# Moving one-off work between rounds of a fused attention and mixture-of-experts kernel

## The diff under test

In the attention rounds: ScalarE instead of VectorE copies the queries of tiles 1, 2 and 3; the keys of tile 1 are turned and copied in round 1 and not in round 0; the four VectorE instructions of the routing probabilities move from round 5 to round 14; ScalarE's rounding of weights and tokens goes to odd rounds, and that of one part of the second half of weights to round 25; two VectorE subtractions of low parts move by one round; the queue that issues the transfers places the sink values of the first batch before the first weight matrix, not after it, the third value tile and the probabilities. In the products: in the first stage an addition and the low part before it change places on VectorE, and in the stage that opens the last block two ScalarE instructions do.

```diff
--- before.py
+++ after.py
@@ -17,7 +17,7 @@
 TURN_LAG = 1
 VALUE_LAG = 3
 
-QUERIES_BY_ACT = 8
+QUERIES_BY_DVE = range(4, 8)
 MASKED = -8.0e9
 INV_2PI = 0.15915494309189535
 TWO_PI = 6.2831855
@@ -451,6 +451,7 @@
             load_values(1)
             load_keys(4)
             load_queries(4)
+            place_sinks(0)
             load_parts(w1_raw, 0, 0, w1_landed)
             load_parts(w1_raw, 0, 2, w1_landed)
             load_values(2)
@@ -467,8 +468,8 @@
                     load_queries(t + 3)
                 if 3 <= t < T:
                     load_values(t)
-                if t % TPB == 1:
-                    place_sinks(t // TPB)
+                if t == TPB + 1:
+                    place_sinks(1)
                 if t in (9, 10):
                     load_parts(w2_raw, 1, 2 * (t - 9), w2_landed)
             store_inverse(T - 1)
@@ -758,8 +759,10 @@
 
             def copy_queries(t):
                 act.wait_ge(q_turned, t + 1)
-                act.wait_ge(scores_done, PAIRS * (t - 1))
-                nc.scalar.activation(q_t[:, t % 2], turn_bank[:].rearrange("p (k s) -> p k s", k=PAIRS), ACT.Copy)\
+                if t >= 2:
+                    act.wait_ge(scores_done, PAIRS * (t - 1))
+                source = out_bank if t == 1 else turn_bank
+                nc.scalar.activation(q_t[:, t % 2], source[:].rearrange("p (k s) -> p k s", k=PAIRS), ACT.Copy)\
                     .then_inc(q_ready, 1)
 
             def copy_half(source, at, target, after, signal):
@@ -879,17 +882,20 @@
                 if i < ND:
                     exp_head(i, 0)
                     exp_head(i, 1)
+                if i == 1:
+                    copy_queries(1)
                 if 0 <= i - TURN_LAG < ND:
                     copy_own(i - TURN_LAG)
                 if i < ND:
                     exp_head(i, 2)
                     exp_head(i, 3)
-                if i % 2 == 0 and QUERIES_BY_ACT <= i // 2 + 1 < T:
+                if i >= 2 and i % 2 == 0 and i // 2 + 1 < T and i // 2 + 1 not in QUERIES_BY_DVE:
                     copy_queries(i // 2 + 1)
-                if i in (9, 11, 14, 15, 16, 17):
-                    first_hi(*divmod((9, 11, 14, 15, 16, 17).index(i), 3))
-                if i in (18, 20, 23):
-                    tokens_hi(0, (18, 20, 23).index(i))
+
+                if i in (7, 11, 13, 15, 17):
+                    first_hi(*divmod((7, 11, 13, 15, 17).index(i), 3))
+                if i in (19, 21, 23):
+                    tokens_hi(0, (19, 21, 23).index(i))
                 if i == ND:
                     tokens_hi(0, 3)
                     keep_1(0)
@@ -898,6 +904,7 @@
                     tokens_hi(0, 5)
                     keep_2(0)
                     tokens_hi(0, 6)
+                    first_hi(1, 2)
                 if i == ND + 2:
                     second_hi(0, 0)
                     keep_3(0)
@@ -912,8 +919,12 @@
                     second_hi(s, 1)
                     keep_1(a)
                 if is_gated(s):
-                    whole(n)
-                    keep_2(a)
+                    if s == FIRST[3]:
+                        keep_2(a)
+                        whole(n)
+                    else:
+                        whole(n)
+                        keep_2(a)
                     fold(n)
                     cosine(n)
                     keep_3(a)
@@ -1028,10 +1039,8 @@
 
             def copy_queries(t):
                 dve.wait_ge(q_turned, t + 1)
-                if t >= 2:
-                    dve.wait_ge(scores_done, PAIRS * (t - 1))
-                source = out_bank if t == 1 else turn_bank
-                nc.vector.tensor_copy(q_t[:, t % 2], source[:].rearrange("p (k s) -> p k s", k=PAIRS))\
+                dve.wait_ge(scores_done, PAIRS * (t - 1))
+                nc.vector.tensor_copy(q_t[:, t % 2], turn_bank[:].rearrange("p (k s) -> p k s", k=PAIRS))\
                     .then_inc(q_ready, 1)
 
             def copy_sinks(t):
@@ -1088,14 +1097,11 @@
                         merge(j)
                         mask_head(j, 0)
                         mask_head(j, 1)
-                if i == 0:
+                if i == 1:
                     copy_keys(1)
-                elif i == 1:
-                    copy_queries(1)
-                    copy_keys(2)
-                elif i % 2 == 1 and (i + 3) // 2 < T:
+                if i % 2 == 1 and (i + 3) // 2 < T:
                     copy_keys((i + 3) // 2)
-                elif i % 2 == 0 and i // 2 + 1 < QUERIES_BY_ACT:
+                elif i % 2 == 0 and i // 2 + 1 in QUERIES_BY_DVE:
                     copy_queries(i // 2 + 1)
                 if i % 2 == 0 and 0 <= (i - 2) // 2 < T:
                     invert_sums((i - 2) // 2)
@@ -1103,10 +1109,10 @@
                     if later((i - 3) // 2):
                         copy_sinks((i - 3) // 2)
                     copy_inverse((i - 3) // 2)
-                if i == 5:
+                if i == 14:
                     route()
-                if i in (19, 21):
-                    tokens_lo(0, (19, 21).index(i))
+                if i in (20, 22):
+                    tokens_lo(0, (20, 22).index(i))
                 if i == ND:
                     tokens_lo(0, 2)
                     tokens_lo(0, 3)
@@ -1225,8 +1231,12 @@
                     gated_lo(n + 6)
                     gated_lo(n + 7)
                 else:
-                    relu_lo(a, 11)
-                    add_22(a)
+                    if s == 0:
+                        add_22(a)
+                        relu_lo(a, 11)
+                    else:
+                        relu_lo(a, 11)
+                        add_22(a)
                     relu_lo(a, 22)
                     relu_lo(a, 12)
                     add_21(a)
@@ -1474,17 +1484,16 @@
                     scores(2 * i)
                     scores(2 * i + 1)
                 if i == 1:
+                    turn_keys(1)
                     turn_queries(1)
                 if i == ND:
                     pe.wait_ge(masked_ready, NQ)
                     product(0, 1)
                 if 0 <= i - TURN_LAG < ND:
                     turn_weights(i - TURN_LAG)
-                if i == 0:
-                    turn_keys(1)
-                elif i % 2 == 1 and (i + 3) // 2 < T:
+                if i % 2 == 1 and (i + 3) // 2 < T:
                     turn_keys((i + 3) // 2)
-                elif i % 2 == 0 and i // 2 + 1 < T:
+                elif i >= 2 and i % 2 == 0 and i // 2 + 1 < T:
                     turn_queries(i // 2 + 1)
                 if i % 2 == 1 and 0 <= (i - 3) // 2 < T - 1:
                     turn_sinks((i - 3) // 2)
```

## The computation

```python
# q, k, v: (2, 8, 768, 64); n_sink 4, window 128
scores = q @ k.T / sqrt(64)
keep = (key < 4) | ((query - key >= 0) & (query - key < 128))
a = softmax(where(keep, scores, -1e9))
x = (a @ v)                       # to (1536 tokens, 512)

p = domain_probs / (domain_probs.sum(-1, keepdims=True) + 1e-9)   # (1536, 4)
out = 0
for e in range(4):                # w1 (4, 512, 1024), w2 (4, 1024, 512)
    out += p[:, e:e + 1] * (maximum(x @ w1[e], 0) @ w2[e])

h = out @ w_in                    # (512, 2048)
result = (h * cos(h)) @ w_out     # (2048, 512)
```

## Where the time went without the edit

| what | value |
|---|---|
| median of three executions | 843.74 us |
| the profiled execution, its own time | 842.75 us |
| its span in the trace | 841.0 us |
| TensorE busy in the span | 831.9 us (99%) |
| VectorE, ScalarE, GpSimd busy | 456.8, 456.1, 558.1 us |
| from 8 to 20 us: TensorE, VectorE, ScalarE busy | 11.55, 11.49, 9.37 us of 12 |
| from 40 to 60 us: TensorE, VectorE, ScalarE busy | 20.00, 16.52, 17.55 us of 20 |
| from 60 to 80 us: TensorE, VectorE, ScalarE busy | 18.34, 17.09, 17.05 us of 20 |
| from 200 to 700 us: TensorE busy | 500.0 us of 500 |

### Profiler output for the unedited kernel

One profiled execution on the slowest core, in us unless ns is written; L12 is line 12 of the kernel. 1 busy time (PEld: TensorE's weight loads), 2 busy tenths in 40 slices (PEclk: granted clock), 3 DMA queues, 4 the chain that ended last, 5 costly groups with the idle time before them and its releaser, 6 DMA issues.

```text
span 841.0 us, 13631 instructions
## 1 busy us (share of the span) xinstructions
PE 831.9 (99%) x4590; PEld 743.1 (88%) x4590; DVE 456.8 (54%) x942; ACT 456.1 (54%) x981; POOL 558.1 (66%) x424
## 2 busy tenths in 40 slices
PE   8999999999999999999999999999999999999998
PEld 6777988988998998998998998998998998998996
DVE  6888723433433438443443333348757759756755
ACT  6698634433423525523523523536857859867863
POOL 4879996475475878565565565978385399685450
PEclk9999999999999999999999999999999999999999
DMA  9774231221131130231131121121120230520202
GB/s 213 173 184 128 76 120 44 89 94 43 65 101 50 51 100 24 78 101 51 51 101 51 51 101 50 52 100 51 51 101 20 82 101 1 177 100 18 84 1 76
DMA packets 73251, 67.29 MB, mean 80 GB/s; under 512 B 40704, under 2 KB 46944, under 8 KB 73184
## 3 DMA queue, kind: packets, MB, share of 16 engines
q1 hardware_dynamic: 73184, 66.42, 25.2%
HBM read 62.96 MB, written 3.19 MB: 79 GB/s over the span
## 4 chain that ended last, share of the span: by engine, by line
PE 88%; POOL 4%; DVE 3%; issue 2%; SPq 1%; DMA 1%; ACT 1%; ACTq 0%; POOLq 0%
PE scores L1414 11%; PE scores L1418 11%; PE scores L1416 11%; PE scores L1446 10%; PE scores L1444 10%; PE scores L1442 10%; PE bank L1444 5%; PE bank L1446 5%; PE bank L1442 5%; PE bank L1414 3%; PE bank L1416 3%; PE bank L1418 3%; DVE x_lo L1078 1%; POOL weights_t L542 1%; DMA probs_in<-in_moe_domain_probs_dram 1%
## 5 line engine op out<-in xcount | busy, mean ns | idle before, releaser
L621 POOL TENSOR_TENSOR w_lo<-w_raw,w_hi 128x512 fp32r<-128x512 f32 x96 | 129.0, 1353 | 158.4 <-ACT w_hi L780 158.3
L1414 PE MATMUL scores<-x_hi,w_hi 128*128 128x384 f32 x528 | 177.7, 337 | 0.6 <-ACT kept L819 0.3
L1418 PE MATMUL scores<-x_hi,w_lo 128*128 128x384 f32 x528 | 176.7, 335 | 0.0
L1416 PE MATMUL scores<-x_lo,w_hi 128*128 128x384 f32 x528 | 176.6, 334 | 0.0
L628 POOL TENSOR_TENSOR w_lo<-w_raw,w_hi 128x1024 fp32r<-128x1024 f32 x48 | 116.2, 2429 | 65.6 <-ACT w_hi L790 65.6
L790 ACT ACTIVATE w_hi<-w_raw 128x1024 fp32r<-128x1024 f32 x48 | 50.8, 1059 | 191.5 <-PE scores L1446 191.5
L1446 PE MATMUL scores<-w_hi,h_lo 128*128 128x512 f32 x384 | 149.8, 390 | 0.0
L1444 PE MATMUL scores<-w_lo,h_hi 128*128 128x512 f32 x384 | 149.7, 390 | 0.0
L1442 PE MATMUL scores<-w_hi,h_hi 128*128 128x512 f32 x384 | 149.4, 389 | 0.0
L1179 DVE SCALAR_TENSOR_TENSOR acc<-scores,probs,acc 128x512 f32<-128x512 f32 x56 | 41.8, 749 | 116.5 <-PE scores L1446 116.5
L1414 PEld LDWEIGHTS scores<-x_hi,w_hi 128*128 128x128 f32 x528 | 99.1, 188 | 2.5 <-issue 1.7
(11 more groups left out here) (131 smaller groups left out, 1555.2 us busy)
## 6 DMA issues: line engine op xcount, KB each, us to landing
w_raw<-in_moe_w_dram SPq DMA_DIRECT2D x30, 1024.0 KB, 5.0
w_raw<-in_moe_w_in_dram SPq DMA_DIRECT2D x8, 1024.0 KB, 5.0
w_raw<-in_moe_w_out_dram SPq DMA_DIRECT2D x8, 1024.0 KB, 5.1
v_nat<-in_v_dram SPq DMA_DIRECT2D x12, 256.0 KB, 3.6
norm<-routing_dram SPq DMA_DIRECT2D x24, 128.0 KB, 3.2
out_dram<-acc SPq DMA_DIRECT2D x12, 256.0 KB, 4.3
k_nat<-in_k_dram SPq DMA_DIRECT2D x11, 256.0 KB, 3.6
q_nat<-in_q_dram SPq DMA_DIRECT2D x11, 256.0 KB, 3.8
```

The lines of the kernel that those rows point to most:

```text
L621: nc.gpsimd.tensor_tensor(w1_slots(w1_lo, h % 2, part), w1_part(h % 2, part), w1_slots(w1_hi, h % 2, part).bitcast(F32), ALU.subtract)\
L1414: nc.tensor.matmul(target[:, 0:HALF], w1_hi[:, i, slot, d], x_hi[:, n - 1, d], start=first and d == 0, stop=False, skip_group_check=True)
L1416: nc.tensor.matmul(target[:, 0:HALF], w1_hi[:, i, slot, d], x_lo[:, n - 1, d], start=False, stop=False, skip_group_check=True)
L1418: last = nc.tensor.matmul(target[:, 0:HALF], w1_lo[:, i, slot, d], x_hi[:, n - 1, d], start=False, stop=d == 1, skip_group_check=True)
```

## Timing with the edit

About level: a run takes 0.27% less time than it did.

The changed kernel took 840.67 us, the median of eight executions (839.85 to 843.20), and the kernel before 842.95 us beside it: a ratio of 0.9973 with a 95% interval of 0.9961 to 0.9985. The forecast was 840.6 us, which is 3.1 us off the 843.74 us that three executions of the kernel before had given; over its eight executions the gain is 2.3 us.

A forecast was written before the change was run, and what follows sets the result against it. TensorE was taken to bound the kernel, so only its early losses to other engines could be won: 1.4 + 0.5 + 0.8 + 0.3 + 0.1 = 3.1 us, giving 840.6 us, between 838.7 and 842.6 us.

The forecast's parts named there:

- the main bound: Whole kernel: TensorE is busy for all of 200 to 700 us, so only its waits in the first 100 us can go.
- routing: Around round 5: VectorE leaves the masks for 2.58 us, two rounds lose 1.69 us; moving it to round 14 gains 1.4 us.
- queries: From 8 to 20 us: VectorE is busy 11.49 of 12 us; three copies less there give back 0.5 us.
- roundings: Late attention rounds: rounding tokens in even rounds delays the copy TensorE waits for, 0.98 us; odd rounds gain 0.8 us.
- addition: First product stage: the earlier addition takes away a TensorE wait of 0.28 us, counted as 0.3 us.
- last block: Stage opening the last block: the exchange of two ScalarE instructions gains 0.1 us.
- what TensorE wins in the first 100 us reaches the end whole: After the first 100 us: nothing behind has slack, so TensorE's early gains count in full towards the end.
- The feared side: Round 5: early sinks delay weights, GpSimd parts them late, TensorE stalls some 4 us in two or three rounds; about 845.5 us.

## Review

### Why the prediction was right, and where its sum was not

The forecast was 840.6 us and the measured median 840.67 us, with 842.95 us for the kernel before beside it. The direction was right, and so was the main bound, that the gain can only be TensorE's waits of the first 100 us and of the last block. That the times agree to 0.1 us is luck: the forecast took 3.1 us off 843.74 us, the gain was 2.3 us, and the kernel before measured 0.8 us less than it had. Inside the sum, too, terms that were too high (routing and queries, 1.9 us together, of which at most 0.5 us came) met terms that were too low (roundings, addition, last block: 1.2 us forecast, 2.7 us by the traces).

**The main cause of the gain** is the placement of ScalarE's roundings. In the late attention rounds (a round is four heads of 128 queries) ScalarE rounded a block of tokens or weights (0.83 us) ahead of the copy of the attention output that frees TensorE's bank, and TensorE waited up to 0.98 us. In odd rounds behind that copy the roundings hold nothing up: from round 17 to round 22 TensorE takes 16.46 us, not 18.38 us. Putting back only the roundings, with VectorE's two low parts that follow them, cost 1.8 us in the medians (842.49 us; 1.6 us by the ratios to the kernel before, 0.9992 and 0.9973), most of the whole gain. The wait of 0.97 us came back with them, and from round 17 to round 22 TensorE took 18.28 us. The prediction saw the mechanism and read 0.8 us for it, by the one wait it looked at; the term was 1.9 us. The step that fell short was to price a repeated pattern by one of its rows: from the scores of round 21 to those of round 22 TensorE took 4.24 us before and 2.82 us after, which is 1.42 us, and from round 17 to round 18 it took 3.82 and 3.32 us, 0.50 us more that the prediction hadn't looked at: there a rounding of weights stood ahead of the same copy, and TensorE waited 0.43 us.

**The routing, 1.4 us in the prediction, brought 0.5 us at most in the profiled execution.** The move takes four VectorE instructions for the routing probabilities from round 5 to round 14. The mechanism was read rightly up to round 8: the two rounds around the routing fell from 8.48 to 6.79 us. The step that failed was that what TensorE wins in the first 100 us reaches the end whole, as nothing behind has slack. GpSimd, which parts the attention weights by the window and normalises finished tiles, waits until 30.04 us for the softmax reciprocals of the first tile, which come through memory. It then works without a gap until some 52 us, and TensorE needs its parted weights in each round. TensorE is held to GpSimd until round 14, which started 19.12 us after that landing in the changed kernel and, within 0.01 us, in five variants of either kernel. Of the 1.79 us that TensorE was ahead in round 8, 0.50 us were left in round 14. In the kernel before, GpSimd had waited 1.25 us at the same place; that small wait was the sign that its start hung on a transfer and not on TensorE. The kernel before with the routing alone moved took 844.06 us against 843.37 us. With GpSimd's first three normalisations moved to rounds 8, 9 and 10, and not 6, 8 and 10, the changed kernel took 838.90 us, and there the routing back in round 5 cost 1.5 us (840.43 us): the 1.4 us were a true price, behind a second lock. One run stands against a plain zero. In the changed kernel itself the routing back gave a median of 842.07 us, 1.4 us more, though 0.5 us by the ratios to the kernel before (0.9979 and 0.9973, intervals overlapping). Its times fall in clumps, and in its profiled execution, with TensorE's instructions of the opening at 1.7 times their duration, GpSimd had no wait for the reciprocals, so the loss passed through. The lock holds where the opening is fast; how much the routing is worth over all executions stays open between nothing and 1.4 us.

**The copies of early queries by ScalarE and not VectorE, 0.5 us:** nothing. VectorE was nearly full from 8 to 20 us, but put back alone the copies left the time at 840.66 us, and on top of the later normalisations it was 838.66 us against 838.90 us. The step that failed was to take a nearly full engine beside TensorE for the one that holds it up.

**The earlier addition in the first product stage, 0.3 us:** 0.5 us, by the wait of 0.51 us that came back with it. **The exchange of two ScalarE instructions at the last block, 0.1 us:** 0.26 us, by the starts of the two weight loads around it, and TensorE's wait of 0.34 us for ScalarE there is gone; it was not run alone.

**The feared side,** weights that land after GpSimd wants them because the sink values go first in the queue, did not come. With the sink values back behind the weights the kernel took 841.20 us, no better; GpSimd's first sum of weights began at 23.17 us as before (23.18 us), without a wait. With the roundings or the queries put back it did wait for the weights, but 0.29 and 0.41 us and not so that TensorE stood for 4 us.

The sum by the two traces is 0.5 us by round 14, 1.9 us from there to round 22, 0.5 us in the first products and 0.3 us in the last block, less 0.24 us at the seam of attention and products and 0.16 us in the last blocks that no experiment explains: 2.8 us in the spans, 2.3 us in the medians. The 0.5 us between the two can be the landing of the reciprocals, which in three variants came 0.6 to 1.0 us later than in the changed kernel's profiled execution (30.04 us); that one was 0.7 us faster than its median.

### What to carry to other kernels

Before a stall is counted as a gain, look on every other engine for the next wait whose end doesn't depend on the stalled one, here a small transfer through memory in the middle of an engine's program: a short wait there in the trace of before can be a lock that the gain runs into. Move the first consumer of such a transfer later (here two rounds, worth about 2 us) before speeding up what runs beside it. And price a pattern that repeats by the distance between starts of like instructions over the whole stretch, not by its one visible wait.

The kernel with the lowest median here is the changed one with the first three normalisations in rounds 8, 9 and 10 and the copies of queries left on VectorE: 838.66 us, 0.9951 of the kernel before. With the queries on ScalarE it is 838.90 us and 0.9952, which five and six executions don't tell apart.

### What the runs showed of the hardware

- TensorE's instructions of the opening took 1.7 times as long in some executions, up to about 13 us (1.22 against 0.71 us for eight matmuls), with the granted clock read as 1.00, at a price of some 3 us of time where nothing absorbed it (838.9 and 841.8 us). What decides it stays open.
- The queue that issues the transfers was held for several us at one place of the opening: 4.55 us in an issue of 64 KB of sink values (before), 3.94 us in an issue of 256 KB of keys (after), where the median issue of keys took 0.6 us. The store of the reciprocals, 4 KB, was ready at 16.5 us (before) and 15.7 us (after) and left at 23.3 us in both. With the store moved ahead of the keys it was issued at 20.36 us and itself held the queue for 3.20 us. That the queue waits there for the transfers of the opening to be worked off fits, but is not shown.
- A small VectorE instruction was held up beside a GpSimd addition or product. Of the four routing instructions, on at most 48 elements a partition, one took 1.20 us in the kernel before and ended at 24.52 us, 0.08 us after a GpSimd addition (23.18 to 24.44 us). In eight other kernels one of them took 0.89 to 1.41 us and ended within 0.1 us of such a GpSimd instruction, in round 5 as in round 14. In the changed kernel (52.09 to 53.99 us) and four more GpSimd was idle beside them, and none took over 0.23 us. So some 1 us of the 2.6 us for which VectorE was away from the masks was GpSimd's; no run tested it alone.
